# Another order of the first unit's work on ScalarE, VectorE, GpSimd and the load queue

## The edit

Four lists are reordered. The list of TensorE, the lists of the other units and the code of every item stay as they are, and each list holds the same items as before.

- ScalarE: `gains` (the scale table of the layer norm's weights) goes from behind `state` to ahead of `cv 0`; `cv 1` goes ahead of `decay 1`, `cv 2` ahead of `decay 2`, the split `w_hi 0` ahead of `xh 1`, `cv 3` behind `xh 2`; `mean 0` ahead of `xh 3`; later splits, gates and `table` are moved too.
- VectorE: `scale 2` goes ahead of `masked 1 0`; `x_sum 1` goes behind `masked 3`, beside `x_sum 2`; half of the split of the first weight piece goes ahead of `x_low 1`, the other half stays ahead of `x_low 3`; `dots 4` goes from ahead of `masked 4` to behind `conv 2`; `low 1` goes behind `x_sum 4`.
- GpSimd: `pad` earlier; `rk 5` ahead of `ruk 4`; `cv 4` ahead of `kd 4`.
- Load queue: the weight piece in0 ahead of the loads of chunk 4; in1 and out0 ahead of the loads of chunk 5; c2_0 ahead of c1_2 and of the loads of chunk 6.

```diff
 ACT_FIRST = [
-    ("powers",), ("powkt",), ("cv", 0), ("state",), ("decay", 1), ("gains",), ("cv", 1), ("xh", 0), ("decay", 2),
-    ("cv", 2), ("decay", 3), ("xh", 1), ("cv", 3), ("w_hi", 0), ("xh", 2), ("decay", 4), ("xh", 3),
-    ("half_powers",), ("mean", 0), ("w_hi", 1), ("relu", 0), ("relu", 1), ("relu", 2), ("relu", 3), ("table",),
-    ("sig", 0), ("sig", 1), ("sig", 2), ("hi", 0), ("w_hi", 2), ("hi", 1), ("hi", 2), ("relu", 4), ("sig", 3),
...
+    ("powers",), ("powkt",), ("gains",), ("cv", 0), ("state",), ("cv", 1), ("decay", 1), ("xh", 0), ("cv", 2),
+    ("decay", 2), ("w_hi", 0), ("xh", 1), ("xh", 2), ("cv", 3), ("decay", 3), ("mean", 0), ("xh", 3),
+    ("half_powers",), ("decay", 4), ("w_hi", 1), ("relu", 0), ("relu", 1), ("relu", 2), ("sig", 0), ("relu", 3),
+    ("hi", 0), ("sig", 1), ("w_hi", 2), ("sig", 2), ("relu", 4), ("hi", 1), ("w_hi", 3), ("xh", 4), ("relu", 5),
...
 DVE_FIRST = [
-    ("scale", 0), ("scale", 1), ("masked", 0, 0), ("masked", 0, 1), ("dots", 0), ("masked", 1, 0), ("scale", 2),
-    ("dots", 1), ("masked", 1, 1), ("x_sum", 0), ("masked", 2, 0), ("masked", 2, 1), ("scale", 3), ("state", 1),
-    ("dots", 2), ("x_sum", 1), ("x_low", 0), ("masked", 3, 0), ("masked", 3, 1), ("state", 2), ("dots", 3),
-    ("x_sum", 2), ("scale", 4), ("x_low", 1), ("state", 3), ("x_sum", 3), ("w_low", 0, 0), ("w_low", 0, 1),
-    ("x_low", 2), ("x_low", 3), ("dots", 4), ("masked", 4, 0), ("masked", 4, 1), ("centre", 0), ("w_low", 1),
-    ("conv", 0), ("conv", 1), ("conv", 2), ("gated", 0), ("gated", 1), ("conv", 3), ("gated", 2), ("low", 0),
-    ("low", 1), ("x_sum", 4), ("w_low", 2), ("gated", 3), ("conv", 4), ("state", 4), ("low", 2), ("conv", 5),
...
+    ("scale", 0), ("scale", 1), ("masked", 0, 0), ("masked", 0, 1), ("dots", 0), ("scale", 2), ("masked", 1, 0),
+    ("masked", 1, 1), ("dots", 1), ("x_sum", 0), ("masked", 2, 0), ("scale", 3), ("dots", 2), ("masked", 2, 1),
+    ("state", 1), ("x_low", 0), ("masked", 3, 0), ("masked", 3, 1), ("x_sum", 1), ("x_sum", 2), ("dots", 3),
+    ("state", 2), ("w_low", 0, 0), ("x_low", 1), ("x_low", 2), ("scale", 4), ("x_sum", 3), ("state", 3),
+    ("w_low", 0, 1), ("x_low", 3), ("masked", 4, 0), ("centre", 0), ("masked", 4, 1), ("w_low", 1), ("conv", 0),
+    ("conv", 1), ("gated", 0), ("conv", 2), ("dots", 4), ("low", 0), ("conv", 3), ("gated", 1), ("gated", 2),
+    ("x_sum", 4), ("low", 1), ("conv", 4), ("x_low", 4), ("w_low", 2), ("gated", 3), ("low", 2), ("conv", 5),
...
 POOL_FIRST = [
-    ("rk", 0), ("ruk", 0), ("kd", 0), ("rk", 1), ("ruk", 1), ("kd", 1), ("rk", 2), ("ruk", 2), ("kd", 2), ("rk", 3),
-    ("ruk", 3), ("kd", 3), ("rk", 4), ("ruk", 4), ("kd", 4), ("rk", 5), ("ruk", 5), ("cv", 4), ("cv", 5),
...
+    ("rk", 0), ("ruk", 0), ("kd", 0), ("rk", 1), ("ruk", 1), ("kd", 1), ("rk", 2), ("ruk", 2), ("kd", 2), ("pad",),
+    ("rk", 3), ("ruk", 3), ("kd", 3), ("rk", 4), ("rk", 5), ("ruk", 4), ("cv", 4), ("kd", 4), ("ruk", 5), ("rk", 6),
...
 SP_FIRST = [
...
-    ("loads", 4), ("load_w", "in0"), ("loads", 5), ("load_w", "in1"), ("small", "cw"), ("load_w", "out0"),
-    ("load_w", "out1"), ("load_w", "c1_1"), ("small", "half"), ("loads", 6), ("load_w", "c1_2"),
-    ("load_w", "c2_0"), ("loads", 7), ("load_w", "c2_1"), ("load_w", "c2_2"), ("load_v", 6), ("load_v", 7), ("loads", 8), ("results", 0),
+    ("load_w", "in0"), ("small", "cw"), ("loads", 4), ("load_w", "in1"), ("load_w", "out0"), ("loads", 5),
+    ("load_w", "out1"), ("load_w", "c1_1"), ("small", "half"), ("load_w", "c2_0"), ("load_w", "c1_2"), ("loads", 6),
+    ("load_w", "c2_1"), ("load_w", "c2_2"), ("loads", 7), ("load_v", 6), ("load_v", 7), ("loads", 8), ("results", 0),
```

More of the change, by code:

```diff
@@ L95 @@
 ACT_FIRST = [
-    ("powers",), ("powkt",), ("cv", 0), ("state",), ("decay", 1), ("gains",), ("cv", 1), ("xh", 0), ("decay", 2),
-    ("cv", 2), ("decay", 3), ("xh", 1), ("cv", 3), ("w_hi", 0), ("xh", 2), ("decay", 4), ("xh", 3),
-    ("half_powers",), ("mean", 0), ("w_hi", 1), ("relu", 0), ("relu", 1), ("relu", 2), ("relu", 3), ("table",),
-    ("sig", 0), ("sig", 1), ("sig", 2), ("hi", 0), ("w_hi", 2), ("hi", 1), ("hi", 2), ("relu", 4), ("sig", 3),
[L100 to L106, removed]
+    ("powers",), ("powkt",), ("gains",), ("cv", 0), ("state",), ("cv", 1), ("decay", 1), ("xh", 0), ("cv", 2),
+    ("decay", 2), ("w_hi", 0), ("xh", 1), ("xh", 2), ("cv", 3), ("decay", 3), ("mean", 0), ("xh", 3),
+    ("half_powers",), ("decay", 4), ("w_hi", 1), ("relu", 0), ("relu", 1), ("relu", 2), ("sig", 0), ("relu", 3),
+    ("hi", 0), ("sig", 1), ("w_hi", 2), ("sig", 2), ("relu", 4), ("hi", 1), ("w_hi", 3), ("xh", 4), ("relu", 5),
+    ("sig", 3), ("hi", 2), ("weigh", 1), ("sig", 4), ("weigh", 2), ("hi", 3), ("relu", 6), ("w_hi", 4), ("hi", 4),
+    ("sig", 5), ("relu", 7), ("hi", 5), ("sig", 6), ("half_powkt",), ("sig", 7), ("hi", 6), ("hi", 7), ("x2_hi", 0),
+    ("x2_hi", 1), ("x2_hi", 2), ("x2", 0), ("w_hi", 5), ("fhi", 0), ("x2", 1), ("mean", 1), ("x2", 2), ("fhi", 1),
+    ("xh", 5), ("mean", 2), ("table",), ("fhi", 2), ("w_hi", 6), ("sum_hi", 0), ("w_hi", 7), ("fhi", 3), ("w_hi", 8),
+    ("fhi", 4), ("square", 0), ("w_hi", 9), ("fhi", 5), ("fhi", 6), ("square", 1), ("halfway", 6), ("square", 2),
+    ("fhi", 7), ("sum_hi", 1), ("fhi", 8), ("fhi", 9), ("fhi", 10), ("root",), ("fhi", 11), ("xh", 6), ("decay", 7),
+    ("halfway", 7)]
 ACT_PLAN = [
@@ L121 @@
-    ("conv", 0), ("conv", 1), ("conv", 2), ("gated", 0), ("gated", 1), ("conv", 3), ("gated", 2), ("low", 0),
-    ("low", 1), ("x_sum", 4), ("w_low", 2), ("gated", 3), ("conv", 4), ("state", 4), ("low", 2), ("conv", 5),
-    ("x_low", 4), ("scale", 5), ("conv", 6), ("low", 3), ("gated", 4), ("gated", 5), ("w_low", 3), ("low", 4),
-    ("conv", 7), ("low", 5), ("gated", 6), ("gated", 7), ("low", 6), ("low", 7), ("masked", 5, 0), ("dots", 5),
-    ("w_low", 4), ("masked", 5, 1), ("x2_low", 0), ("x2_low", 1), ("x2_low", 2), ("weigh", 1), ("x_sum", 5),
@@ L126 @@
[L126 to L130, removed]
@@ L131 @@
-    ("scaled", 0), ("result", 0), ("state", 7), ("scaled", 1), ("scaled", 2), ("result", 1), ("result", 2)]
+    ("scale", 0), ("scale", 1), ("masked", 0, 0), ("masked", 0, 1), ("dots", 0), ("scale", 2), ("masked", 1, 0),
+    ("masked", 1, 1), ("dots", 1), ("x_sum", 0), ("masked", 2, 0), ("scale", 3), ("dots", 2), ("masked", 2, 1),
+    ("state", 1), ("x_low", 0), ("masked", 3, 0), ("masked", 3, 1), ("x_sum", 1), ("x_sum", 2), ("dots", 3),
+    ("state", 2), ("w_low", 0, 0), ("x_low", 1), ("x_low", 2), ("scale", 4), ("x_sum", 3), ("state", 3),
@@ new lines @@
+    ("w_low", 0, 1), ("x_low", 3), ("masked", 4, 0), ("centre", 0), ("masked", 4, 1), ("w_low", 1), ("conv", 0),
+    ("conv", 1), ("gated", 0), ("conv", 2), ("dots", 4), ("low", 0), ("conv", 3), ("gated", 1), ("gated", 2),
+    ("x_sum", 4), ("low", 1), ("conv", 4), ("x_low", 4), ("w_low", 2), ("gated", 3), ("low", 2), ("conv", 5),
+    ("state", 4), ("w_low", 3), ("gated", 4), ("low", 3), ("scale", 5), ("conv", 6), ("gated", 5), ("low", 4),
+    ("conv", 7), ("gated", 6), ("low", 5), ("gated", 7), ("low", 6), ("low", 7), ("dots", 5), ("w_low", 4),
@@ new lines @@
+    ("masked", 5, 0), ("masked", 5, 1), ("x2_low", 0), ("x2_low", 1), ("x2_low", 2), ("weigh", 1), ("x_sum", 5),
+    ("weigh", 2), ("flow", 0), ("flow", 1), ("w_low", 5), ("centre", 1), ("flow", 2), ("scale", 6), ("w_low", 6),
+    ("flow", 3), ("sum_low", 0), ("x_low", 5), ("centre", 2), ("scale", 7), ("off_mean", 0), ("off_mean", 1),
+    ("masked", 6), ("flow", 4), ("w_low", 7), ("flow", 5), ("dots", 6), ("mid", 6), ("off_mean", 2), ("state", 6),
+    ("w_low", 8), ("flow", 6), ("flow", 7), ("dots", 7), ("sum_low", 1), ("w_low", 9), ("flow", 8), ("variance",),
@@ L132 @@
+    ("x_sum", 6), ("flow", 9), ("masked", 7), ("flow", 10), ("flow", 11), ("newton",), ("scaled", 0), ("x_low", 6),
+    ("result", 0), ("mid", 7), ("scaled", 1), ("result", 1), ("scaled", 2), ("state", 7), ("result", 2)]
 DVE_PLAN = [
```

## The computation

```python
# 1. linear attention with a decaying state, per head
for t in range(S):
    cur = einsum('bhd,bhe->bhde', u * k[t], v[t])
    y[t] = einsum('bhd,bhde->bhe', r[t], state + cur)
    state = w * state + einsum('bhd,bhe->bhde', k[t], v[t])
# 2. gated feed-forward layer, 384 -> 1024 -> 384
h = maximum(x @ w_in, 0)
c = depthwise convolution of h over time, 3 taps
x = (h * sigmoid(c)) @ w_out
# 3. normalised feed-forward layer, 384 -> 1536 -> 384
xn = (x - mean) / sqrt(var + 1e-6) * g_ln
out = x + maximum(xn @ w_ch1, 0) @ w_ch2
```

## The kernel as it stood

| what | value |
|---|---|
| median of 3 runs | 605.89 us (605.52 to 606.2) |
| profiled execution: its own time / its span | 606.24 us / 604.3 us |
| TensorE (PE) busy | 592.9 us, 98% of the span, 5356 matmuls |
| VectorE (DVE) busy | 398.6 us, 66% |
| ScalarE (ACT) busy | 303.8 us, 50% |
| GpSimd (POOL) busy | 134.0 us, 22% |
| granted TensorE clock | 1.0 in every slice |
| chain that ended last | PE 89%, DVE 7%, DMA 1%, issue 1%, ACT 1% |
| one low part of a gated tile, `low` (L1126, DVE) | mean 612 ns |

### Profiler output for the unedited kernel

The page is one execution under the profiler, slowest core; times in us unless marked ns, Lnnn a source line. Parts: engine busy times, 40 slices in busy tenths (PEclk is TensorE's granted clock), DMA queues, the critical chain, the costliest instruction groups (busy, mean ns, idle before and its releaser), DMA issues.

```text
span 604.3 us, 13035 instructions
## 1 busy us (share of the span) xinstructions
PE 592.9 (98%) x5356; PEld 539.6 (89%) x5356; DVE 398.6 (66%) x647; ACT 303.8 (50%) x654; POOL 134.0 (22%) x145
## 2 busy tenths in 40 slices
PE   8899999999999999999999999999999999999997
PEld 4678889999999999999999899999899999999996
DVE  5899988698454895545974549955469644485334
ACT  3888654485442574342854316753238443284421
POOL 5720163101521303510025123044100230000200
PEclk9999999999999999999999999999999999999999
DMA  8954140212212213021022212130210200000001
GB/s 267 293 199 175 31 157 2 78 46 77 78 31 86 85 37 109 9 78 46 2 78 77 62 54 85 44 111 0 78 46 2 78 1 1 16 31 1 1 1 44
DMA packets 14506, 40.74 MB, mean 67 GB/s; under 512 B 2160, under 2 KB 7408, under 8 KB 14448
## 3 DMA queue, kind: packets, MB, share of 16 engines
q1 hardware_dynamic: 14448, 39.91, 20.6%
HBM read 35.18 MB, written 4.72 MB: 66 GB/s over the span
## 4 chain that ended last, share of the span: by engine, by line
PE 89%; DVE 7%; DMA 1%; issue 1%; ACT 1%; SPq 0%; POOL 0%; DVEq 0%; ACTq 0%; POOLq 0%
PE acc L484 14%; PE att_hid L484 14%; PE acc L486 13%; PE acc L485 13%; PE att_hid L485 13%; PE att_hid L486 13%; PE att_hid L558 2%; PE sc_ps L504 1%; PE att_hid L584 1%; DMA const<-consts 1%; PE sc_ps L524 1%; DVE w_lo L1016 1%; PE att_hid L617 1%; DVE conv_sb L1113 1%; DVE conv_sb L1115 1%
## 5 line engine op out<-in xcount | busy, mean ns | idle before, releaser
L484 PE MATMUL acc<-ring_hi,w_hi 128*128 128x440 f32 (+1 forms) x420 | 154.4, 368 | 1.0 <-issue 0.7
L486 PE MATMUL acc<-ring_hi,w_lo 128*128 128x440 f32 (+1 forms) x420 | 151.6, 361 | 0.0
L485 PE MATMUL acc<-ring_lo,w_hi 128*128 128x440 f32 (+1 forms) x420 | 151.5, 361 | 0.0
L1163 DVE SCALAR_TENSOR_TENSOR ring_lo<-att_hid,ring_hi 128x440 fp32r<-128x440 f32 (+1 forms) x84 | 51.2, 613 | 110.4 <-ACT ring_hi L852 110.0
L852 ACT ACTIVATE ring_hi<-att_hid 128x440 fp32r<-128x440 f32 (+1 forms) x84 | 44.7, 533 | 115.6 <-PE att_hid L486 115.6
L484 PE MATMUL att_hid<-x_hi,w_hi 128*128 128x440 f32 (+1 forms) x252 | 94.2, 374 | 0.1
L485 PE MATMUL att_hid<-x_lo,w_hi 128*128 128x440 f32 (+1 forms) x252 | 91.6, 363 | 0.0
L486 PE MATMUL att_hid<-x_hi,w_lo 128*128 128x440 f32 (+1 forms) x252 | 91.2, 362 | 0.0
L484 PEld LDWEIGHTS acc<-ring_hi,w_hi 128*128 128x128 f32 x420 | 78.9, 188 | 6.6 <-issue 1.3
L485 PEld LDWEIGHTS acc<-ring_lo,w_hi 128*128 128x128 f32 x420 | 78.9, 188 | 5.3 <-issue 0.9
L486 PEld LDWEIGHTS acc<-ring_hi,w_lo 128*128 128x128 f32 x420 | 78.8, 188 | 5.0
(11 more groups left out here) (166 smaller groups left out, 946.3 us busy)
## 6 DMA issues: line engine op xcount, KB each, us to landing
raw_n<-rkv_n SPq DMA_DIRECT2D x22, 576.0 KB, 3.9
rk<-rk_t SPq DMA_DIRECT2D x22, 448.0 KB, 4.2
w_raw<-weights SPq DMA_DIRECT2D x10, 768.0 KB, 7.7
out<-x SPq DMA_DIRECT2D x18, 220.0 KB, 2.2
v_turned<-v_odd SPq DMA_DIRECT2D x18, 96.0 KB, 4.0
first_raw_n<-rkv_n SPq DMA_DIRECT2D x2, 576.0 KB, 12.2
first_rk<-rk_t SPq DMA_DIRECT2D x2, 448.0 KB, 9.1
out<-x SPq DMA_DIRECT2D x3, 218.0 KB, 2.4
```

What stands on the lines that cost most here:

```text
L484: mm(ps, lh, rh, start=start, stop=False)
L485: mm(ps, lh, rl, start=False, stop=False)
L486: return mm(ps, ll, rh, start=False, stop=stop)
L1163: stt(ring_lo[:, tile % RING, 0:n], hid[f % 2][:, 0:n], 0.0, f32_of(ring_hi[:, tile % RING, 0:n]), ALU.max, ALU.subtract).then_inc(dve_fl, 1)
```

## A guess before measuring

TensorE, busy 499.61 of 504 us from 100 us on, was taken as the bound, so only earlier inputs could gain. 1.5 us of VectorE idle time plus 0.6 us at `x_sum 4` gave 605.89 - 2.1 = 603.8 us, range 601.9 to 605.6.

## Measured

Change in run time: +0.76%.

The changed kernel took 610.39 us (median of 4, 609.02 to 613.09) against 606.05 us for the kernel before: a ratio of 1.0076 with a 95% interval of 1.004 to 1.0112, so it is slower by 4.3 us. The profiled execution was the longest of the four (613.09 us, span 611.2 us), so its trace shows a little more loss than the median does.

The account below looks back on a forecast made before the run.

Parts of the forecast that it names:

- The early gain: Between 15 and 35 us, 1.5 of the 2.37 us in which VectorE stands idle was counted as recovered.
- the direct cost: Over the whole kernel: no operation is added, so nothing is paid directly.
- the 0.6 us counted for `x_sum 4`: Ahead of `xt 4`, TensorE's 1.25 us wait was to shrink by 0.6 us, with one `low` put behind that sum.
- the lead to last: After the early gains, TensorE is full and the 2.1 us lead should last to the end.
- The way to a slower time that the prediction named: First layer: later `dots 4` and `rk 5` delay `x_sum 4` and gates; near 608.4 us; slower by over 0.2%: chance 0.11.

## Afterwards

### Why the prediction was wrong

The forecast was 603.8 us, 2.1 us less than before; the measured time is 610.39 against 606.05 us, 4.3 us more.

**The main cause.** GpSimd's products on chunks 4, 5 and 6 came into the stretch from 34 to 54 us, in which VectorE, busy over 98%, makes the gates of the first layer. VectorE's items with both inputs in SBUF became about twice as long beside them (0.67 to 1.24 and 1.44 us), 4.1 us in all; TensorE waited 0.63, 2.23 and 2.30 us for products and for VectorE, where it had waited 1.25 us in all before, and behind these gaps its clock stood at its lower level from 59 to 66 us, which cost about 2.7 us more: TensorE went from 2.97 us ahead of the kernel before to 3.63 behind. Shown from two sides: five idle products on GpSimd, added to the kernel before in the same stretch, cost 2.7 us by themselves; and with GpSimd's list alone put back, TensorE began the second layer 4.6 us earlier than in the changed kernel, by the traces. In the time this second side shows only once the second loss below is out of the way as well: 607.5 against 609.75 us, with intervals that overlap.

**Three orders bring the products there.** GpSimd's own list has the first product of chunk 5 (`rk 5`) ahead of two of chunk 4, and those of chunk 6 ahead of `cv 5`. The load list brings chunk 5 behind the weight pieces in1 and out0, so that the first of its products on GpSimd starts at 33.2 instead of 29.9 us. The new load list alone, on the kernel before, made it slower: 607.37 against 605.9 us. And VectorE's list has `dots 4`, the reduction on which GpSimd's `cv 4` waits, behind `conv 2`: GpSimd waited 4.87 us for it, and `cv 4` and the two products behind it ran from 41.6 us on, beside `conv 3` and the gates. With GpSimd's list, the centring and `dots 4` all put back, `cv 4` ran at 37.8 us and `conv 3` was back at 0.67 us, but the late products of chunk 5 and `cv 4` then stretched `conv 0` to 1.43 and 1.13 us.

**A second loss was hidden behind the first.** In VectorE's list the centring of the weight piece c1_1 was moved behind two items, one of which waits for TensorE. TensorE's wait for that piece is only 0.96 us in the changed kernel, because TensorE is late there anyway. With GpSimd's list put back it was 2.89 us, and the kernel took 611.67 us, no less than the 610.39 of the full change. With both put back it took 607.5 us; with the centring alone, 609.75.

**The early gain came in the size forecast, but for another reason.** The prediction counted 1.5 us of VectorE's idle time from 15 to 35 us as recovered, because ScalarE's scale table and the piece in0 come earlier. In the changed kernel's trace TensorE's lead grew by 1.64 us between the transpose of chunk 0 and the first full tile of the first layer (from 1.33 to 2.97 us), and the wait of 0.52 us for the last low part of the start was gone. But VectorE's idle time in these windows fell only from 2.37 to 1.45 us, by 0.9; another 1.4 us came from two of its items, the scaling for chunk 4 and the split of in0, which were shorter (1.34 instead of 2.04 and 1.92 instead of 2.64 us) because GpSimd hardly worked beside them any more. With the new load list alone, which leaves the scale table where it was, the lead grew by 1.41 us with hardly any idle time recovered. So the collision that made the loss also made the larger part of this gain, and that the 1.5 us came out was in part luck. In the traces of the seven kernels with the new load list that were built to find the cause it grew by 0.8 to 1.6 us, and by 0.57 us in one that had the old order of the start, so single traces scatter.

**The steps that failed.** First, the sum put the direct cost at nothing, since no operation is added: it took the durations of VectorE's items as fixed, while the change altered what GpSimd does beside them, and 4.1 us of VectorE's time was the price from 34 to 55 us. Second, the 0.6 us counted for `x_sum 4`, the sum that TensorE waits for ahead of the transpose of chunk 4: with one `low` less ahead of it, the wait should have shrunk from 1.25 us; it was 2.23 us, and 0.63 us more just before. Third, TensorE was to be full from the start on and the lead to last: VectorE was 3.69 us ahead at the end of the start and 1.16 us ahead at `x_sum 4`, the rest having gone into its longer items, and as it had no spare time in the first layer it could not make them up. The way to a slower time that the prediction named, a late `x_sum 4` through the later `dots 4` and GpSimd's product `rk 5`, was the right place, and its 608.4 us was nearer than the forecast. It was held for a matter of late inputs only, lacked the stretched items and the clock, and was given too small a chance, 0.11.

**What stays open.** With GpSimd's list, the centring and `dots 4` all put back, the kernel still took 607.47 us against 605.71, though its one trace is 0.6 us ahead of the kernel before at the end; in that trace the lead of 2.07 us at the transpose of chunk 4 is down to 0.17 us two transposes later, in the second layer. Its executions spread from 605.59 to 609.75 us, mostly with the clock up. The load list by itself costs 1.5 us, so it may hold this rest, and so may ScalarE's new order, which no run tested alone; but the attempt to put it back on top took 618.2 us, since ScalarE's new order waits for the early piece, and so told nothing. TensorE's idle time with no releaser, 0.92 and 1.48 us in the changed kernel's trace and 0.69 us in that of before, wasn't explained either.

### What to carry to other kernels

A new order with the same operations is not free: ask for each moved GpSimd item which VectorE items will run beside it, and price those with two SBUF inputs at up to twice their length, as here, above all where VectorE is full. Where one engine is full over a stretch, an earlier start of its consumer is no gain there unless that engine keeps its own lead; and an idle gap on TensorE can cost the lower clock behind it as well as itself. Lists of several engines that were made for each other can't be judged by undoing one of them: look in the trace for the wait that comes next.

### What the runs showed of the hardware that was not expected

- One program, two groups of times: with GpSimd's list and the centring put back, executions took 605.5 to 606.8 us where the mean granted clock was 1.0, and 608.3 to 610.1 us where it was 0.996 or 0.997. A difference of 0.003 to 0.004 in a mean over the whole span goes with about 2.9 us. The clock is not all of the scatter: with `dots 4` put back as well, two executions with a mean clock of 1.0 took 605.9 and 608.53 us.
- With idle matmuls in the two gaps of the changed kernel the clock stayed at its upper level, and the group of 16 small matmuls behind them took 1.16 instead of 2.08 us. The Trainium skill, page "TensorE: Matmul & The Clock Gate", section "What's actually happening", says that the rate is set by how busy the engine has been recently; these traces agree, with 0.50 behind the idle gaps and 1.00 behind the filled ones. A gap does not bring the drop each time: with GpSimd's list and the centring put back the trace has one of 2.06 us, and 1.00 in the windows behind it.
- The collision goes both ways: GpSimd's `cv 5` of 128x384 took 2.28 us beside a weight split on VectorE (1.75 us, its usual length, begun just before), and `cv 4` 0.83 us where it ran in the kernel before.
